# Gate weights kept in longer runs, two weight loads moved to another half of a step, and a first expert weighed one step later

## What was changed

Six things are changed.

1. `mix_kept` is laid out so that a row of 384 weights is one run of 1536 bytes; it is written by three DMAs, and `load_share` reads 128 x 384 in place of 128 x 3 x 128.
2. In the fast steps, the load of the quad two ahead moves from the down half (behind the second `load_fast_w`) to the start of the next step's up half, ahead of `load_share`. At the end of step 11, `load_share(1)` and the load of quad 51 move ahead of two `load_fast_w` and of the six stores of the first half's result.
3. On PE, in the fast steps, P4 of a step's last quad is preceded by nine of the twelve matmuls of group 0.
4. The gate's rounds are spread: 0 in step 4's last quad, 1 to 4 in its down half, 5, 6 and 7 in quads 1 to 3 of step 5, with the column sums moved to fit.
5. The first expert's result is copied without weights at the end of step 4, and ACT multiplies it by its weights in step 5 (`weigh_first`), before DVE adds the second expert.
6. The low part of the sums in step 4 goes from POOL to DVE.

```diff
-        mix_kept = nc.dram_tensor("mix_kept", [NT * E, P], F32)
+        mix_kept = nc.dram_tensor("mix_kept", [TB * E, WIDE * P], F32)
...
-                            sp.dma_start(share[e % 2][:, half, :].rearrange("p (a i) -> p a i", a=WIDE),
-                                         rows[half].unsqueeze(0).to_broadcast([P, WIDE, P])).then_inc(share_in[e % 2], 16)
+                            row = (TB // 2 + half) * E + e
+                            sp.dma_start(share[e % 2][:, half, :], mix_kept[row:row + 1, :].to_broadcast([P, HALF])).then_inc(share_in[e % 2], 16)
...
-                        sp.dma_start(mix_kept[:], mix_rows()).then_inc(mix_saved, 16)
+                        for a in range(WIDE):
+                            sp.dma_start(mix_kept[:, a * P:(a + 1) * P], mix_rows(a)).then_inc(mix_saved, 16)
...
                         load_fast_up(FAST_QUAD + 2)
-                        for m in range(3):
-                            load_fast_w(m)
+                        load_fast_w(0)
+                        load_share(1)
+                        load_fast_up(FAST_QUAD + 3)
+                        load_fast_w(1)
+                        load_fast_w(2)
...
-                    load_share(e + 1)
-                    for i in range(FP - 1):
-                        load_fast_up(quad + UP_BUFS + i)
+                    if s > FAST:
+                        load_fast_up(quad + 2)
+                        load_share(e + 1)
+                        load_fast_up(quad + 3)
+                    load_fast_up(quad + 4)
+                    load_fast_up(quad + 5)
                     for k in range(7):
                         load_fast_w(7 * e + 3 + k)
-                        if k == 1:
-                            load_fast_up(quad + UP_BUFS + FP - 1)
...
                 def fast_down(s):
                     every, last = range(FT // 2), s == STEPS - 1
+                    group(s, 0, every[:-1])
                     p4(s * FP + FP - 1)
-                    group(s, 0, every)
+                    group(s, 0, every[-1:])
...
-                            if s == GATE and i == 2:
-                                token_sums(0)
...
-                                token_sums(i - 1)
+                                token_sums(i - 2)
+                            elif s == GATE + 1 and i < 3:
+                                token_sums(i + 5)
...
+                def weigh_first():
+                    act.wait_ge(gate_step, 3 + SINK_STEPS * ROUNDS)
+                    for t in range(QB):
+                        act.wait_ge(acc_ready, outs_before[GATE] + t + 1)
+                        nc.scalar.activation(acc(0, t), acc(0, t), ACT.Copy, scale=mix[:, mix_of(t), 0:1]).then_inc(first_weighed, 1)
...
                     if s == GATE and i == 3:
-                        round_on(1)
+                        round_on(0)
+                    if s == GATE + 1 and i > 0:
+                        round_on(i + 4)
...
-                                nc.vector.tensor_scalar(acc(c, t), part, weight, None, ALU.mult).then_inc(acc_ready, 1)
+                                nc.vector.tensor_copy(acc(c, t), part).then_inc(acc_ready, 1)
```

More of the change, by code:

```diff
@@ L48, in mixture_kernel @@
     NT = N // P
+    WIDE = 3
+    TB = NT // WIDE
     W = 3 * BLOCK
@@ L235, in mixture_kernel @@
         mix_saved = sem("mix_saved")
+        first_weighed = sem("first_weighed")
         down_summed = sem("down_summed")
@@ L367, in fast_bank, with mix_rows @@
             return (g_ps, a_ps[1], c_ps[1], b_ps[1])[n % 4]
-        def mix_rows():
-            return parts[0:NT * E, V11, 0:P]
+        def mix_rows(a):
+            return parts[a * TB * E:(a + 1) * TB * E, V11, 0:P]
         def logits_kept():
@@ L516, in load_share @@
                         if e == 0:
-                            sp.wait_ge(mix_saved, 16)
+                            sp.wait_ge(mix_saved, 16 * WIDE)
                         elif e == 1:
@@ L521, in load_share @@
                             sp.wait_ge(scaled, 4 * FP * (e - 1))
-                        rows = mix_kept[:].rearrange("(a b e) i -> a b e i", a=WIDE, e=E)[:, TB // 2:TB, e, :].rearrange("a b i -> b a i")
                         for half in range(2):
-                            sp.dma_start(share[e % 2][:, half, :].rearrange("p (a i) -> p a i", a=WIDE),
-                                         rows[half].unsqueeze(0).to_broadcast([P, WIDE, P])).then_inc(share_in[e % 2], 16)
+                            row = (TB // 2 + half) * E + e
+                            sp.dma_start(share[e % 2][:, half, :], mix_kept[row:row + 1, :].to_broadcast([P, HALF])).then_inc(share_in[e % 2], 16)
                 for s in range(FAST):
@@ L757, in _ @@
                     sum_down(s, 2)
-                    low_sums(s, 2)
                     if s < FAST - 1:
@@ L1124, in second_part @@
                             elif s == GATE and i > 1:
-                                token_sums(i - 1)
+                                token_sums(i - 2)
+                            elif s == GATE + 1 and i < 3:
+                                token_sums(i + 5)
                         if s < FAST:
-                            down(s, {j: (lambda it=j + 2: token_sums(it)) for j in range(1, 6)} if s == GATE else {})
+                            down(s, {2 * n + 1: (lambda it=n + 2: token_sums(it)) for n in range(3)} if s == GATE else {})
                         else:
@@ L1339, in copy_mix @@
                     act.wait_ge(mix_turned, 1)
-                    nc.scalar.copy(mix_rows(), g_ps[0:NT * E, 0:P]).then_inc(mix_copied, 1)
+                    nc.scalar.copy(parts[0:NT * E, V11, 0:P], g_ps[0:NT * E, 0:P]).then_inc(mix_copied, 1)
                 def high(e, k, i):
@@ L1485, in down_work @@
                                 split_up((s + 1) * FP + 1 + j - DOWN_BUFS, piece)
+                    if s == GATE + 1:
+                        weigh_first()
                     if s >= GATE:
                         high_sums(s, 3)
+                def weigh_first():
[3 more added lines that the diff above has]
+                        nc.scalar.activation(acc(0, t), acc(0, t), ACT.Copy, scale=mix[:, mix_of(t), 0:1]).then_inc(first_weighed, 1)
                 def early_x(*slots):
@@ L1829, in quad_work @@
                     if s == GATE and i == 3:
-                        round_on(1)
+                        round_on(0)
+                    if s == GATE + 1 and i > 0:
+                        round_on(i + 4)
                     if i > 0:
                         hidden21(s, i - 1)
-                    if s == GATE and i == 2:
-                        round_on(0)
                     if i == 2:
@@ L1862, in quad_work @@
                         split_down(1)
-                    elif s > GATE and i == 1:
+                    elif s >= GATE and i == 1:
                         low_sums(s, 0)
@@ L1868, in gate_down_work @@
                     split_down(tile)
+                    round_on(2)
+                    for piece in range(len(PIECES)):
+                        split_up(quad, piece)
+                    split_down(tile + 1)
                     round_on(3)
-                    split_up(quad, 0)
-                    split_up(quad, 1)
-                    round_on(4)
[L1873 to L1882, removed]
+                    split_down(tile + 2)
+                    low_sums(s, 2)
+                    for piece in range(len(PIECES)):
+                        split_up(quad + 1, piece)
+                    split_down(tile + 3)
+                    round_on(4)
                 def down_work(s):
@@ L1887, in down_work @@
                     if gate:
-                        round_on(2)
+                        round_on(1)
                     hidden21(s, FP - 1)
@@ L1901, in down_work @@
                         split_x(turn, 1)
-                    if GATE < s < FAST - 1:
+                    if GATE <= s < FAST - 1:
                         low_sums(s, 1)
@@ L1940, in take @@
                             if e == 0:
-                                nc.vector.tensor_scalar(acc(c, t), part, weight, None, ALU.mult).then_inc(acc_ready, 1)
+                                nc.vector.tensor_copy(acc(c, t), part).then_inc(acc_ready, 1)
                             else:
+                                if e == 1:
+                                    dve.wait_ge(first_weighed, t + 1)
                                 nc.vector.scalar_tensor_tensor(acc(c, t), part, weight, acc(c, t),
@@ L2100, in _ @@
                     take(s)
-                    if s > GATE:
+                    if s >= GATE:
                         low_sums(s, 3)
```

9 lines of the change are left out of this document (removed).

## What the kernel has to compute

```python
logits = x @ w_gate                      # 1536 tokens x 8 experts
P = np.exp(logits - logits.max())
for _ in range(8):
    P /= P.sum(1, keepdims=True) + 1e-09
    P /= P.sum(0, keepdims=True) + 1e-09
    P *= N / E
for e in range(E):
    h = np.maximum(x @ w1[e], 0.0)
    out += P[:, e:e + 1] * (h @ w2[e])
```

## Where the time went without the edit

| what | value |
|---|---|
| time of the runs, median of 3 | 1369.96 us (1369.71 to 1371.21) |
| time of the profiled execution | 1372.64 us |
| its span, first to last instruction | 1370.8 us |
| TensorE clock granted, mean over the span | 0.989 |
| PE busy | 1317.0 us (96%) |
| DVE, ACT, POOL busy | 879.6, 578.5, 497.1 us (64%, 42%, 36%) |
| DMA | 311.31 MB, mean 227 GB/s |

### Profiler output for the unedited kernel

How to read it: one execution, slowest core, us unless ns; L and a number is a source line. 1 busy time by engine, 2 the same in 40 slices (tenths; PEclk the granted TensorE clock), 3 DMA queues, 4 the chain that set the end, 5 groups by cost and what they waited for, 6 DMA issues and landing times.

```text
span 1370.8 us, 22616 instructions
## 1 busy us (share of the span) xinstructions
PE 1317.0 (96%) x8119; PEld 1246.1 (91%) x8119; DVE 879.6 (64%) x1506; ACT 578.5 (42%) x1155; POOL 497.1 (36%) x502
## 2 busy tenths in 40 slices
PE   9999999999999999989999999589999999999998
PEld 7899999999879898879989898589999999999998
DVE  8876687586787576656766576454655646464556
ACT  7974445263526353535445353232232414232232
POOL 6554030414273644444554522313241504233150
PEclk9999999999999999999999999889999999999999
DMA  9723121216496968777786967867777686778735
GB/s 330 237 80 108 47 77 47 79 46 242 173 328 234 367 259 333 286 278 274 302 318 262 355 238 246 290 241 252 261 224 248 205 273 234 267 265 238 265 105 170
DMA packets 138896, 311.31 MB, mean 227 GB/s; under 512 B 8000, under 2 KB 88224, under 8 KB 130592
## 3 DMA queue, kind: packets, MB, share of 16 engines
q1 hardware_dynamic: 138784, 309.82, 63.9%
HBM read 189.16 MB, written 120.64 MB: 226 GB/s over the span
## 4 chain that ended last, share of the span: by engine, by line
PE 77%; DMA 12%; DVE 4%; POOL 3%; SPq 2%; ACT 1%; issue 1%; ACTq 0%; POOLq 0%; DVEq 0%
PE bank L902 39%; PE bank L1011 13%; PE bank L971 10%; PE bank L968 10%; DMA fast_w<-down_kept 5%; DMA down_raw<-w_down 3%; DMA down_kept<-dsum_hl 2%; PE bank L818 2%; DVE up_hl L1710 2%; PE bank L801 2%; PE bank L785 1%; DMA up_hl<-up_kept 1%; DVE dsum_hl L1739 1%; SPq L511 1%; SPq L583 1%
## 5 line engine op out<-in xcount | busy, mean ns | idle before, releaser
L902 PE MATMUL bank<-xc_h,up_hl 128*128 128x384 f32 x2240 | 590.7, 337 | 30.1 <-DMA up_hl<-up_kept 18.5
L902 PEld LDWEIGHTS bank<-xc_h,up_hl 128*128 128x128 f32 x2240 | 408.5, 189 | 38.9 <-issue 20.2
L902 PE MATMUL bank<-xc_l,up_hl 128*128 128x384 f32 x1120 | 376.1, 336 | 0.0
L1011 PE MATMUL bank<-fast_h,fast_w 128*128 128x384 f32 x896 | 236.3, 339 | 8.1 <-DMA fast_w<-down_kept 8.1
L971 PE MATMUL bank<-down_hl,hid_h 128*128 128x512 f32 x768 | 238.0, 391 | 2.4 <-DVE down_hl L1715 2.3
L902 PEld LDWEIGHTS bank<-xc_l,up_hl 128*128 128x128 f32 x1120 | 211.5, 189 | 1.4
L1011 PEld LDWEIGHTS bank<-fast_h,fast_w 128*128 128x128 f32 x896 | 164.0, 189 | 10.4 <-DMA fast_w<-down_kept 10.4
L971 PEld LDWEIGHTS bank<-down_hl,hid_h 128*128 128x128 f32 x768 | 143.1, 188 | 31.6 <-DVE down_hl L1715 4.1
L1710 DVE TENSOR_TENSOR up_hl<-up_raw,up_hl 128x768 fp32r<-128x768 f32 x138 | 140.9, 1055 | 17.0 <-ACT up_hl L1231 15.1
L1011 PE MATMUL bank<-fast_l,fast_w 128*128 128x384 f32 x448 | 151.4, 338 | 0.0
L971 PE MATMUL bank<-down_hl,hid_l 128*128 128x512 f32 x384 | 149.9, 390 | 0.0
(11 more groups left out here) (160 smaller groups left out, 1777.4 us busy)
## 6 DMA issues: line engine op xcount, KB each, us to landing
up_kept<-up_hl SPq DMA_DIRECT2D x32, 1792.0 KB, 9.9
up_hl<-up_kept SPq DMA_DIRECT2D x32, 1792.0 KB, 8.7
fast_w<-down_kept SPq DMA_DIRECT2D x56, 1024.0 KB, 5.8
down_kept<-dsum_hl SPq DMA_DIRECT2D x32, 1024.0 KB, 6.1
up_raw<-w_up SPq DMA_DIRECT2D x48, 512.0 KB, 5.2
down_raw<-w_down SPq DMA_DIRECT2D x96, 256.0 KB, 3.2
down_kept<-down_hl SPq DMA_DIRECT2D x32, 512.0 KB, 5.6
v_sb<-vw SPq DMA_DIRECT2D x44, 256.0 KB, 4.5
```

Of the source, the lines that this page charges most:

```text
L902: mm = nc.tensor.matmul(ps[:, 0:HALF], a[quad % UP_BUFS][:, w, k, :], b[x][:, k, :], start=(n == 0 and not add), stop=(n == 5), skip_group ...
L1011: mm = nc.tensor.matmul(ps[:, 0:HALF], w[:, f, a, half * P:half * P + P], x[b], start=(f == 0 and a == b), stop=(f == FT // 2 - 1 and a == 1))
```

## A guess before measuring

PE, busy for 96% of the span, was taken as the bound, with 42 us of waits to win. Terms 6.7 + 15.4 + 8.1 - 2 + 4.4 + 3.7 = 36.3 gave 1334 us; range 1328 to 1364.

## Measured

New time over old: 0.9707, so faster.

| what | before | after |
|---|---|---|
| time of the runs, median of 4 each | 1369.84 us (1369.61 to 1371.21) | 1330.62 us (1326.78 to 1331.68) |
| ratio, with its 95% interval | | 0.9707 (0.9686 to 0.9727) |
| time and span of the profiled execution | 1372.64, 1370.8 us | 1326.78, 1325.0 us |
| TensorE clock granted, mean | 0.989 | 0.998 |

The change takes 39.2 us off the medians; 36 were predicted (1334 us). The two profiled executions lie 45.9 us apart: that of before is 2.8 us above its median, that of after is the fastest of its four.

The account below looks back on a forecast made before the run.

Parts of the forecast that it names:

- x: Time the gate weights take of SP's queue once in longer runs: taken as 2.5 us, bounds 1.0 to 9.1.
- a cost per piece and not per byte: Gate-weight loads: pieces fall from 768 to 256, so a third of 7.2 us, 2.4, would remain.
- The prediction's model: SP's queue: loads served in order of issue at 382 GB/s, with 1.5 us before the data and 1.3 behind.
- the prediction's margins: Fast steps: the third quad's load has 1.1 us to spare, the next up load 3.6 - x = 1.1.
- The slow clock: Step 12, behind quad 51's wait: 2.2 us counted as gained, 1.0 taken off for some slow clock.
- another 1.1 us: Step 12: the fourth down load would land late for group 6 and cost 1.1 us.
- The third quad's load: Moved to the up half, it frees the down load that group 10 wants: 7 waits, gain 8.1 us.
- -2: Charge of 2 us for some loads that slip in seven fast steps, where both margins are thin.
- A: Rival: the gate weights take as long as before (x about 6.4); 1363 us, chance 0.2.
- B: Rival: the longer run of gate weights is slower (x = 9.1); 1387 us, chance 0.06.
- C: Rival: DVE bounds step 5, a wait of 3.5 us in place of 0.9; 1339 us, chance 0.12.
- D: Rival: the third quad's load is 1 us late in seven steps, 7 us; 1341 us, chance 0.1.

Follow-up runs that it names:

- far_odd: The changed kernel with the gate weights in three pieces of 512 bytes, 16.5 KB apart; 1330.72 us, ratio 0.9732 to before.
- short_far: The changed kernel with part 1 alone undone: gate weights again in three pieces of 512 bytes, 16 KB apart; 1355.09 us, ratio 0.9904 to before.
- old_queue: The changed kernel with part 2 alone undone: SP's loads in the order of before; 1352.36 us, ratio 0.9877 to before.
- after_again: The changed kernel run again, unedited; 1329.36 us, ratio 0.9710 to before.
- better: The changed kernel with gate weights and quad 51 also ahead of the first down load, and round 6 behind a split in step 5; 1332.64 us.

## Review

### Why the prediction was right, and where a step was not

- **The gate weights (part 1): the gain was near, the reason and x were wrong.** The step that failed is "which looks like a cost per piece and not per byte". far_odd has the old pieces, as many and as long, and they take 1.4 us and not 5.9; at 640 B they take 2.3. The cost was that of the 16 KB between them. x is then 1.2 by the landings and not the 2.5 that a third of the pieces had given. The prediction's model finds about the same in step 13: the third quad's load, issued at 908.95, landed 9.5 us later, at 918.45, the next one at 924.3 (915.62 + 8.7); the data of the first end 1.3 earlier, and x = 924.3 - 1.3 - 4.8 - 917.15 = 1.05, the lower bound of the prediction (full rate). In step 12 it finds x = 2.0 where the landings show 1.1, so it is good to about 1 us there. In step 8 PE waited 0.60 us where 1.1 were expected: 7.0 us gained, 6.7 predicted. That part 1 came out near in spite of a wrong x is partly luck: in steps 13 to 18 any x below 3.6 costs nothing by the prediction's margins.
- **Quad 51 ahead (part 2): right in its mechanism, with luck in the sum.** 2.77 us of wait stay, 3.2 predicted. The slow clock was priced wrong on both sides. The rows below are the seven products behind quad 51's wait, in before and after; the third number from the end is the granted clock, 0.81 and 0.83, between the levels of 1.2 and 2.4 GHz. The 42 matmuls took 9.1 and 8.9 us where 7 x 1.04 = 7.3 is the full rate: 1.8 us lost in before, where I had carried over 2.2 from step 8, and 1.6 in after, where I had put 1.0. The change gains next to nothing there, not 1.2 us. The fourth down load was not late, since x was smaller, so "another 1.1 us" was not paid. The two errors cancel, and the result is 15.8 us against 15.4. (The row between them is used below.)

```profile
894.77:903.86 9.09, 9.08 (x42) 8.76 (x42) 2.50 (x5) 2.37 (x5) 1.26 (x1) 0.81 0.45 164
990.32:993.73 3.41, 3.41 (x13) 3.41 (x12) 0.55 (x1) 0.00 (x0) 0.00 (x0) 0.50 0.78 249
...
866.73:875.66 8.93, 8.93 (x43) 8.93 (x44) 2.49 (x5) 2.36 (x5) 2.46 (x3) 0.83 1.10 386
```

- **The third quad's load (part 2): right, and better than said.** No wait for a down load is left, and no up load is late in steps 13 to 19; the third quad's loads land 9.5 to 10.9 us after their issue, in time for PE in every step. Only six steps have gate weights ahead of an up load (13 to 18), not the seven of the prediction. The "-2" for some that slip was not paid. With x = 6 it would have been more than paid, which short_far shows.
- **P4 (part 3): mis-sized.** 4.4 us of waits were worth 6.8, because the six matmuls behind each wait took 0.30 us longer too. The seven waits for down loads cost so in the same way, but less: steps 13 to 19 and the last gain 17.6 us, P4 gives 6.8, the waits' own length 8.1, and 2.7 are left. Of these 1.7 are a stretch of before at half clock (990.32 to 993.73, the second of the rows above), behind the longest of the seven waits, and 1.0 is 0.15 for each wait. old_queue agrees: its seven waits of 7.7 us, at a granted clock of 1.00 throughout, lengthen this stretch by 8.8 us.
- **The gate (4, 5, 6): as predicted, so far as the runs can tell.** A new wait of 1.09 us before P1 of quad 3, 0.9 predicted, and 3.4 us net against 3.7. It is at the limit of what the medians tell; the chains, 3.8 us apart, are clearer.
- **The sum.** The terms that I had too small (2 + 2.4 + 2.7 in the fast steps, 1.7 of it the slow clock of one execution of before) would have made the prediction 7 us too slow; the median shows 3 of them. That it came so near is partly luck: what the fast steps gave above the forecast, other steps did not give in every run. The rest is in steps 6 to 11, which differ by 6.6 us between two profiles of the same kernel: against before they give 9.1 us in the profile above and 2.5 in after_again's, where the prediction had 6.7.
- **The rivals.** A and B fell with x. short_far, where x stays long, gains 15 us where A had 7: P4 gives 2.4 more, and the late up loads cost 15.2 us in six steps (61.2 us a step and not 58.65) where A had 19.6 in seven. C and D did not come.

### What to carry to other kernels

Before a small load is blamed on its number of pieces, change the distance between them and nothing else: at 16 KB the pieces cost four times what they cost at 16.5 KB. Price a queue's order together with the time of what stands in it: two edits that bring 11 and 3 us alone brought 30 together, because each one's wait stood behind the other's. And a wait of PE is worth more than its length. It was 0.3 us more for one of 0.55, and 1.6 for one of 2.8 behind which the clock was low; behind the 3.06 of better the clock stayed at 1.00, and the step was 3.3 us longer. So look at the granted clock behind each wait before you price it.

### What was not expected of the hardware

- Two broadcasts of three 512-byte pieces to 128 partitions take 1.4 us of the queue at a distance of 16.5 KB, 2.3 at 640 B, 3.6 at 4 KB and 5.9 at 16 KB; as one run of 1536 bytes they take 1.2.
- Six matmuls of 128 x 384 took 1.34 us behind a wait of 0.55 us and 1.04 us with none; in step 5 twelve took 2.36 behind 1.09, where twelve others take 2.08.
- The same kernel's steps 6 to 11 took 376.0 and 382.6 us in two executions, its fast steps, but for 0.4 us, the same.
